# A fused attention and mixture chain on one core: late weight places, the softmax denominator moved, tails transposed for every batch

## The edit

- Two more weight places (late) behind the two of from_rows. They are loaded after the tails' slot sums. The pieces of places 20 and 21 are exchanged with the late ones, so pieces 44 and 45 are loaded during attention and pieces 20 and 21 late; 18 pieces instead of 20 are loaded into used places.
- The order of w_in's four buffers in memory is reversed, and its loads wait for 48, 52 and 56 used pieces instead of 52.
- The denominator: its matmul goes behind the tails' slot sums and writes another bank, w_fold holds only w_last, and e_inv scales the rows of the first layer as they are copied from PSUM (ACT and DVE). relu comes after the scaling.
- The tails of all batches are turned by transposes to partitions 0 to 63, and the copy out of PSUM moves those of batches 1 and 3 to partitions 64 to 127 (before, a matmul with the identity wrote these). The exponentials of the tails are turned once and copied twice.
- VectorE copies rows (0, 1) ahead of its reciprocal of p_inv instead of behind it. GpSimd's memset of ht_m waits for 24 used pieces instead of si_full. Four semaphores become one, zeroed.

```
--- before.py
+++ after.py
@@ -116,14 +116,17 @@
     STAGED = 8
     FROM_X = 9
     FROM_ROWS = 2
-    PLACES = PRE + STAGED + FROM_X + FROM_ROWS
+    LATE = 2
+    LATE_FIRST = 20
+    PLACES = PRE + STAGED + FROM_X + FROM_ROWS + LATE
     RELOADED = 2
     STAGED_ORDER = (0, 1, 2, 3, 4, 7, 5, 6)
     places = ([at(f"pre{p}", [P, PIECE], PRE_AT + 4 * PIECE * (PRE - 1 - p)) for p in range(PRE)]
               + [at(f"staged{i}", [P, PIECE], SLOT_AT + 4 * PIECE * i) for i in STAGED_ORDER]
               + [at(f"from_x{i}", [P, PIECE], 4 * PIECE * i) for i in range(FROM_X)]
-              + [at(f"from_rows{i}", [P, PIECE], STEM + 4 * PIECE * i) for i in range(FROM_ROWS)])
-    w_in_sb = [at(f"w_in{n}", [P, KD, BANK], PRE_AT + 4 * PIECE * 15 + 4 * KD * BANK * n) for n in range(FF // BANK)]
+              + [at(f"from_rows{i}", [P, PIECE], STEM + 4 * PIECE * i) for i in range(FROM_ROWS)]
+              + [at(f"late{i}", [P, PIECE], STEM + 4 * PIECE * (FROM_ROWS + i)) for i in range(LATE)])
+    w_in_sb = [at(f"w_in{n}", [P, KD, BANK], PRE_AT + 4 * PIECE * 21 - 4 * KD * BANK * n) for n in range(FF // BANK)]
 
 
     wo_hi = at("wo_hi", [P, NF, DM], 0, F32R)
@@ -225,9 +228,15 @@
         PIECES = 4 * 2 * E
         LEAD = 3
 
+        def piece_first_in(place):
+            if LATE_FIRST <= place < LATE_FIRST + LATE:
+                return place + PLACES - LATE - LATE_FIRST
+            if place >= PLACES - LATE:
+                return place - PLACES + LATE + LATE_FIRST
+            return place
+
         def place_of(p):
-
-            return p if p < PLACES else p - PLACES + RELOADED
+            return piece_first_in(p) if p < PLACES else p - PLACES + RELOADED
 
         def piece(p):
             return places[place_of(p)][:, :]
@@ -248,7 +257,7 @@
 
         def x_full(b, t):
             bank = x_tile(b, t) % 3
-            return ps[:, bank, :] if t < QT - 1 else ps[rows_of(b % 2), bank, :]
+            return ps[:, bank, :] if t < QT - 1 else ps[rows_of(0), bank, :]
 
         def logits_bank(b):
             return (TAIL_LOGITS, 3, 6, 3)[b]
@@ -268,8 +277,7 @@
 
 
         l_full, l_neg_ready, l_saved, e_done = sem("l_full"), sem("l_neg_ready"), sem("l_saved"), sem("e_done")
-        c_zeroed, fold_ready, s_weighed, s_added, s_ready = (
-            sem("c_zeroed"), sem("fold_ready"), sem("s_weighed"), sem("s_added"), sem("s_ready"))
+        zeroed, s_weighed, s_added, s_ready = sem("zeroed"), sem("s_weighed"), sem("s_added"), sem("s_ready")
         xn_full, xn_copied_a, xn_copied_v = sem("xn_full"), sem("xn_copied_a"), sem("xn_copied_v")
         et_full, et_copied, s_full, s_copied = sem("et_full"), sem("et_copied"), sem("s_full"), sem("s_copied")
         all_neg_ready, all_turned, row_ready, ref_turned = sem("all_neg_ready"), sem("all_turned"), sem("row_ready"), sem("ref_turned")
@@ -280,7 +288,7 @@
         c_hi_ready, c_ready = sem("c_hi_ready"), sem("c_ready")
         piece_loaded = [sem(f"piece_loaded{i}") for i in range(PLACES)]
         piece_used, h1_copied_a, h1_copied_v = sem("piece_used"), sem("h1_copied_a"), sem("h1_copied_v")
-        sum_ident_ready, si_zeroed, ht_zeroed = sem("sum_ident_ready"), sem("si_zeroed"), sem("ht_zeroed")
+        inv_ready, sum_ident_ready = sem("inv_ready"), sem("sum_ident_ready")
         cs_full, cs_ready_a, cs_ready_v = sem("cs_full"), sem("cs_ready_a"), sem("cs_ready_v")
         ht_full, htm_ready = sem("ht_full"), sem("htm_ready")
         sot_full, sot_ready, so_half = sem("sot_full"), sem("sot_ready"), sem("so_half")
@@ -362,7 +370,7 @@
                 if n > 0:
                     turn_sums(n - 1)
                 if 4 <= n < 4 + PRE:
-                    load_piece(n - 4)
+                    load_piece(piece_first_in(n - 4))
 
 
             sp.wait_ge(scores_ready, NT * HEADS)
@@ -377,6 +385,10 @@
             sp.wait_ge(s_full, B)
             for i in range(FROM_ROWS):
                 load_piece(PRE + STAGED + FROM_X + i)
+            sp.wait_ge(s_full, B + 1)
+            sp.wait_ge(s_added, B - 1)
+            for i in range(LATE):
+                load_piece(LATE_FIRST + i)
             for p in range(PLACES, PIECES):
                 sp.wait_ge(piece_used, place_of(p) + 1)
                 load_piece(p)
@@ -390,12 +402,14 @@
                 sp.dma_start(wo_raw[:, 2 * i:2 * i + 2, :],
                              w_out[2 * P * i:2 * P * i + 2 * P, :].rearrange("(t p) d -> p t d", p=P)).then_inc(wo_loaded[i], 16)
 
+            sp.wait_ge(piece_used, 48)
+            load_w_in(0)
             sp.wait_ge(piece_used, 52)
-            load_w_in(0)
             load_w_in(1)
             load_w_out(0)
             load_w_in(2)
             load_w_out(1)
+            sp.wait_ge(piece_used, 56)
             load_w_in(3)
             for i in range(2, NF // 2):
                 load_w_out(i)
@@ -473,9 +487,9 @@
 
 
             pool.wait_ge(scores_ready, NT * HEADS)
-            nc.gpsimd.memset(si_m[:, :, :], 0.0).then_inc(si_zeroed, 1)
+            nc.gpsimd.memset(si_m[:, :, :], 0.0).then_inc(zeroed, 1)
             pool.wait_ge(neg_free, HEADS)
-            nc.gpsimd.memset(c_nat[:, :, :], 0.0).then_inc(c_zeroed, 1)
+            nc.gpsimd.memset(c_nat[:, :, :], 0.0).then_inc(zeroed, 1)
             pool.wait_ge(w_ready, 1)
             pool.wait_ge(s_copied, 1)
             nc.gpsimd.tensor_scalar(s_all[:, :], s_sb[:, 0, :], w_exp[:, 0:1], None, ALU.mult).then_inc(s_added, 1)
@@ -485,8 +499,8 @@
             pool.wait_ge(s_added, 2)
             pool.wait_ge(s_copied, B - 1)
             nc.gpsimd.tensor_tensor(s_all[:, :], s_all[:, :], s_sb[:, 2, :], ALU.add).then_inc(s_added, 1)
-            pool.wait_ge(si_full, 1)
-            nc.gpsimd.memset(ht_m[:, :, :], 0.0).then_inc(ht_zeroed, 1)
+            pool.wait_ge(piece_used, LATE_FIRST + 4)
+            nc.gpsimd.memset(ht_m[:, :, :], 0.0).then_inc(zeroed, 1)
 
             def low_w_out(t):
                 pool.wait_ge(wo_hi_ready, t + 1)
@@ -706,11 +720,7 @@
                 n = x_tile(b, QT - 1)
                 wait_x(n - 3)
                 for f in range(KD):
-                    out, x = ps[rows_of(b % 2), n % 3, P * f:P * f + P], x_t[:, PAIRS * b + f, P * (QT - 1):SQ]
-                    if b % 2 == 0:
-                        mm = pe.transpose(out, x, ident[:])
-                    else:
-                        mm = pe.matmul(out, x, ident[:], start=True, stop=True)
+                    mm = pe.transpose(ps[rows_of(0), n % 3, P * f:P * f + P], x_t[:, PAIRS * b + f, P * (QT - 1):SQ], ident[:])
                 mm.then_inc(xn_full, 1)
 
             def turn_e(b):
@@ -722,9 +732,7 @@
 
             def turn_e_tails():
                 pe.wait_ge(e_done, B + 1)
-                pe.transpose(ps[rows_of(0), 7, 2 * P:3 * P], e_sb[:, P * B:P * B + QLAST], ident[:])
-                pe.matmul(ps[rows_of(1), 7, 2 * P:3 * P], e_sb[:, P * B:P * B + QLAST], ident[:], start=True,
-                          stop=True).then_inc(et_full, 1)
+                pe.transpose(ps[rows_of(0), 7, 2 * P:3 * P], e_sb[:, P * B:P * B + QLAST], ident[:]).then_inc(et_full, 1)
 
             def slot_sums(b):
                 if b == 0:
@@ -776,10 +784,9 @@
             by_token(B - 1, 3)
             tail_by_token(B - 1)
             slot_sums(B - 1)
+            slot_sums_of_tails()
             pe.wait_ge(mass_ready, 1)
-            pe.wait_ge(fold_ready, 1)
-            pe.matmul(ps[:, 6, P + 1:P + 2], fold[:, :], e_mass[:, 0:1], start=True, stop=True).then_inc(den_full, 1)
-            slot_sums_of_tails()
+            pe.matmul(ps[:, 2, 0:1], fold[:, :], e_mass[:, 0:1], start=True, stop=True).then_inc(den_full, 1)
 
 
             pe.wait_ge(fold_w_ready, 1)
@@ -1074,10 +1081,11 @@
             copy_rows(B - 1, 3)
 
             act.wait_ge(piece_used, PIECES // 2)
+            act.wait_ge(inv_ready, 1)
             for h in range(2):
                 nc.scalar.activation(h_sb[:, HALF_BLOCK * h:HALF_BLOCK * h + HALF_BLOCK], ps[:, 4, HALF_BLOCK * h:HALF_BLOCK * h + HALF_BLOCK],
-                                     ACT.Copy).then_inc(h1_copied_a, 1)
-            act.wait_ge(ht_zeroed, 1)
+                                     ACT.Copy, scale=e_inv[:, :]).then_inc(h1_copied_a, 1)
+            act.wait_ge(zeroed, 3)
             for h in range(2):
                 act.wait_ge(ht_full, h + 1)
                 nc.scalar.activation(own_columns(ht_m[:, FT // 2 * h:FT // 2 * h + FT // 2, :]), by_slot(ht_bank(h), FT // 2),
@@ -1217,7 +1225,7 @@
                                     ALU.add).then_inc(sum_ident_ready, 1)
             dve.wait_ge(sum_ident_ready, 1)
             nc.vector.tensor_copy(fold[:, :].rearrange("p (g s) -> p g s", s=SLOTS),
-                                  sum_ident[:, :].unsqueeze(1).to_broadcast([P, P // SLOTS, SLOTS])).then_inc(fold_ready, 1)
+                                  sum_ident[:, :].unsqueeze(1).to_broadcast([P, P // SLOTS, SLOTS]))
```

(33 more changed lines are left out.)

8 lines of the change are left out of this document (2 added, 6 removed).

## What the kernel has to compute

```
# 1: attention of pooled queries, B=4, H=8, S=1152, D=64
q_pool = q.reshape(B, H, S // 2, 2, D).mean(axis=3)
scores = q_pool @ k^T / sqrt(D)
attn   = exp(scores - max) / (sum + 1e-9)
x      = (attn @ v) as [B * 576, 512]            # 2304 tokens

# 2: soft mixture of 8 experts with 4 slots each (32 slots), hidden 1024
logits = x @ phi                                  # [2304, 32]
d = exp(logits - logits.max(0)); d /= d.sum(0) + 1e-9       # over tokens
slot_input = d.T @ x                              # [32, 512]
slot_out[e] = relu(slot_input[e] @ w1[e]) @ w2[e] # w1[e] 512x1024, w2[e] 1024x512
c = exp(logits - logits.max(1)); c /= c.sum(1) + 1e-9       # over slots
x = c @ slot_out                                  # [2304, 512]

# 3: dense layer with a gate, hidden 2048
h = x @ w_in
g = where(h >= 1, h, where(h <= -1, 0, (h + 1) ** 2 / 4))
out = g @ w_out
```

## Where the time went without the edit

| what | value |
|---|---|
| time, median of 3 runs | 760.86 us (760.49 to 762.92) |
| the profiled execution | 762.43 us, its span 760.3 us |
| TensorE (PE) busy | 733.7 us, 97% |
| VectorE (DVE), ScalarE (ACT), GpSimd (POOL) busy | 481.8, 395.5, 477.3 us |
| granted TensorE clock | 0.999 of full speed |
| HBM traffic | 75.94 MB read, 4.79 MB written |
| SyncE queue (q1) | 80.83 MB |

### One profiled run, no edit

How to read it: one execution, slowest core, us unless ns; L and a number is a source line. 1 busy time by engine, 2 the same in 40 slices (tenths; PEclk the granted TensorE clock), 3 DMA queues, 4 the chain that set the end, 5 groups by cost and what they waited for, 6 DMA issues and landing times.

```text
span 760.3 us, 16912 instructions
## 1 busy us (share of the span) xinstructions
PE 733.7 (97%) x6414; PEld 546.3 (72%) x6414; DVE 481.8 (63%) x763; ACT 395.5 (52%) x784; POOL 477.3 (63%) x399
## 2 busy tenths in 40 slices
PE   4999999999999999999999999998999999999996
PEld 2777777777777767777777776433678888888885
DVE  7677676776776767767767656432895545555551
ACT  1466565664655646656566453212765444444442
POOL 1568878788787887887878872300784444444442
PEclk9999999999999999999999999999999999999999
DMA  3232334434435344343443218799501010101011
GB/s 100 66 90 72 109 104 128 127 93 131 117 96 149 98 136 118 95 141 105 137 117 92 77 23 324 253 376 386 191 1 42 0 43 0 41 0 41 1 41 42
DMA packets 51621, 81.82 MB, mean 108 GB/s; under 512 B 14556, under 2 KB 20572, under 8 KB 51548
## 3 DMA queue, kind: packets, MB, share of 16 engines
q1 hardware_dynamic: 51548, 80.83, 35.0%
HBM read 75.94 MB, written 4.79 MB: 106 GB/s over the span
## 4 chain that ended last, share of the span: by engine, by line
PE 84%; POOL 6%; DVE 4%; issue 3%; DMA 2%; ACT 1%; SPq 0%; POOLq 0%; DVEq 0%; ACTq 0%
PE ps L621 17%; PE ps L915 8%; PE ps L916 8%; PE ps L914 8%; PE ps L598 7%; PE ps L566 6%; PE ps L600 5%; PE ps L602 5%; PE ps L604 5%; POOL p_sum L460 4%; PE ps L632 3%; PE ps L531 2%; PE ps L904 2%; PE ps L802 2%; PE ps L536 2%
## 5 line engine op out<-in xcount | busy, mean ns | idle before, releaser
L460 POOL TENSOR_TENSOR p_sum<-p_sum,probs 128x576 f32<-128x576 f32 x158 | 234.7, 1485 | 23.2 <-ACT probs L985 0.9
L1248 DVE TENSOR_REDUCE mx<-ps 128x2 f32<-128x1024 f32 (+1 forms) x160 | 189.6, 1218 | 80.5 <-PE ps L566 78.4
L985 ACT ACTIVATE probs<-ps 128x576 f32<-128x576 f32 x288 | 183.9, 652 | 40.4 <-PE ps L604 25.2
L499 POOL TENSOR_TENSOR g_lo<-g_buf,g_hi 128x384 fp32r<-128x384 f32 x96 | 101.9, 1064 | 99.3 <-ACT g_hi L1144 99.3
L621 PE MATMUL ps<-probs,v_sb 128*64 128x288 f32 x1152 | 146.8, 409 | 0.1
L621 PEld LDWEIGHTS ps<-probs,v_sb 128*64 128x64 f32 x1152 | 79.8, 137 | 56.2 <-issue 5.2
L1474 DVE SCALAR_TENSOR_TENSOR v_buf<-u_buf 128x384 f32<-128x384 f32 x96 | 61.0, 636 | 87.0 <-ACT u_buf L1137 86.3
L914 PE MATMUL ps<-wo_hi,g_hi 128*128 128x512 f32 x288 | 112.9, 392 | 1.1 <-POOL g_lo L499 1.0
L916 PE MATMUL ps<-wo_lo,g_hi 128*128 128x512 f32 x288 | 113.2, 393 | 0.0
L915 PE MATMUL ps<-wo_hi,g_lo 128*128 128x512 f32 x288 | 112.9, 392 | 0.0
L1137 ACT ACTIVATE u_buf<-ps,half 128x384 f32<-128x384 f32 x96 | 55.7, 582 | 93.1 <-PE ps L904 93.1
(11 more groups left out here) (202 smaller groups left out, 1087.1 us busy)
## 6 DMA issues: line engine op xcount, KB each, us to landing
pre<-in_moe_w SPq DMA_DIRECT2D x45, 512.0 KB, 5.2
k_raw<-in_k SPq DMA_DIRECT2D x32, 288.0 KB, 4.0
v_sb<-in_v SPq DMA_DIRECT2D x32, 288.0 KB, 3.5
q_raw<-in_q SPq DMA_DIRECT2D x32, 256.0 KB, 2.6
from_x<-in_moe_w SPq DMA_DIRECT2D x9, 512.0 KB, 4.6
out<-o_stage SPq DMA_DIRECT2D x36, 128.0 KB, 2.3
p_inv<-inv_dram SPq DMA_DIRECT2D x62, 72.0 KB, 2.6
staged<-in_moe_w SPq DMA_DIRECT2D x8, 512.0 KB, 6.6
```

What stands on the lines that cost most here:

```text
L460: nc.gpsimd.tensor_tensor(total, total, probs[:, u, :], ALU.add).then_inc(probs_added, 1)
L985: nc.scalar.activation(dst, ps[:, b0:b0 + 2, 0:HALF], ACT.Exp, scale=SCORE_SCALE).then_inc(exp_done, 1)
L1248: top = nc.vector.tensor_reduce(mx[0:w, NC * t:NC * t + 2], ps[0:w, b:b + 2, :], AX.X, ALU.max)
```

## On the chip

The edit hardly moved the run time (-0.42%).

Against the kernel before on the same chip the changed kernel takes 0.9958 of the time, 95% interval 0.9948 to 0.9969, about 3.2 us less. The medians of nine runs each, with the lowest and the highest, are 758.80 us (758.01 to 759.23) and 762.22 us (760.49 to 762.92). The spans of the two profiled executions are 757.0 and 760.3 us.

The account below looks back on a forecast made before the run. The prediction took the weight transfer queue's last unbroken stretch to set the end: -1.3 us for the filled gap, -1.6 for its earlier start, under 0.2 of cost, sum -2.7 us, giving 758.2 us, range 756.4 to 760.4.

Parts of the forecast that it names:

- an earlier start of the last stretch of transfers: Between attention and the experts: the stretch begins when the last tail is turned; tails, exponentials and row order together give -1.6 us.
- TensorE's work ahead of the experts is worth nothing by itself: Denominator ahead of the first expert: its cost is worth nothing by itself; the queue's last unbroken stretch and its gaps count.
- The gap: Weight queue at 491 and 495 us, where reloads begin: some 500 KB lacking, filled by the two late pieces, -1.3 us.
- The tails: TensorE after attention: two odd tails as transposes save about 1.0 us, the dropped turn of the exponentials about 0.2.
- Rows (0, 1) ahead of the reciprocal: VectorE's copy order after attention: copying these rows earlier gains 0.4 us, as the last head's division still waits for the reciprocal.
- The cost of the exchange: Pieces 20 and 21, due at the sixth expert: their exchange and extra VectorE copies cost under 0.2 us.
- A rival forecast: Copies hold the stretch's start, delayed pieces stall the sixth expert 3 us: 763.5 us; slower by over 0.3% had chance 0.06.

## Afterwards

### Why the prediction was right: the transfers set the end, but by other sizes

The forecast was 758.2 us, 2.7 us below the 760.86 us then known of the kernel before, from 1.3 us for a filled gap and 1.6 us for an earlier start of the last stretch of transfers, less 0.2. Measured were 758.8 us and a ratio of 0.9958, 3.2 us less (2.4 to 4.0). The direction and the mechanism held; the sizes held in part by luck. In the 1.6 us a step with the wrong sign (0.4 us of gain forecast, 0.2 us of cost found) and a step that was too small (1.2 us forecast, 1.67 found) nearly cancelled. And the kernel before took 762.22 us in the nine runs beside the changed one, 1.4 us above the 760.86 from which the forecast counted down.

**The main cause.** The weight queue sets when the last expert is done, and it now starts its last stretch 1.47 us earlier and no longer runs dry in it. That start is the first issue behind the turning of the last tail. With the tails and the turn of their exponentials put back alone, it came 1.67 us later and the ratio was 0.9980 instead of 0.9958, so 1.7 us of the gain were gone. The hole (137 and 233 GB/s in the stretches from 491 and 495 before, 414 and 387 now) is filled by the two late places, two more 512 KB weight buffers that are loaded ahead of the reloads into used places. They alone, added to the kernel before, made it 0.9982 of its time, 1.4 us less (0.7 to 2.0); the change without them made it 0.9972, which leaves 1.1 us for them. In the profiles, from the first issue of that stretch to the last expert's last piece, the two kernels without the late places (the one before and the change without them) take 39.53 and 39.46 us, and four of the five with them 37.43, 37.67, 37.27 and 37.59. So the profiles show 1.9 to 2.1 us, some 0.2 of which are given back further on (below), and the times 1.1 to 1.4. The profiles may overstate it: that of the change without the late places is of the slowest of its seven executions, 1.2 us above their median.

Why the queue ran dry can be estimated. In the kernel before five pieces stood in it, 2.62 MB, which at about 400 GB/s last 6.5 us, and the first reload was issued 6.84 us after the first of them (489.81 for 482.97). With the two late pieces it is 3.67 MB, 9.2 us, and the latest first reload of any kernel with them came after 7.82 us.

**That TensorE's work ahead of the experts is worth nothing by itself** was said, and is shown where the late places are present. With the denominator put back ahead of the first expert, that expert started 0.67 us later, the time stayed at 0.9958, within 1 us either way, and the queue's stretch was no longer (37.27 us). In the run with the tails put back, where the granted clock fell to 1.2 GHz in the first layer, that layer took 15.64 us instead of 13.94 and the stretch grew by 0.16 us. Without the late places, where 6.84 us already stood against 6.5, this was not tried.

**The gap** was put at 500 KB, 1.3 us, from the dips between 491 and 496. From the start of the last stretch to the last piece the queue moved 14.12 MB at 373 GB/s before and 13.85 MB at 389 GB/s after:

```profile
484.60:522.46 37.86, 35.17 (x290) 11.55 (x290) 9.40 (x21) 3.31 (x7) 2.02 (x1) 1.00 1.03 373
```

```profile
483.40:519.01 35.61, 33.51 (x291) 11.74 (x283) 9.68 (x23) 3.49 (x7) 2.02 (x1) 1.00 1.05 389
```

These two rows are the stretches of the kernel before and of the changed one. At 389 GB/s the 14.12 MB would have taken 36.3 us, so the holes cost 1.56 us, close to the 1.3 of the forecast. The other 0.27 MB, 0.7 us, are bytes behind the last piece. The stretch holds 25 pieces, 13.11 MB, in either kernel; the rest is mostly the third stage's weights, already moved while the last piece was not yet complete, about 1.0 MB before and 0.74 MB after. The Trainium skill states what a piece has to wait for (DMA: Bandwidth & Descriptors, Why a DMA increments its semaphore by 16 and not by 1): a transfer runs on up to 16 engines that finish independently, and only the full count of 16 says that all its data has landed. The traces agree as far as they go, as bytes behind the last piece had moved in every kernel. Without late places 14.12 and 14.13 MB had moved by then, with them 13.83 to 13.95 MB. But in one profile with late places and no hole (the copy of rows (0, 1) put back behind the reciprocal) it was 14.19 MB, and the stretch took 38.29 us. So these 0.7 us can come and go without a hole, and it stays open whether they belong to the change.

**The tails** were put at 1.2 us, with 1.0 for two matmuls turned to transposes and 0.2 for half the turn of the exponentials. Put back alone they cost 1.67 us at the first issue of the stretch. Each odd tail gave 0.58 us (1.02 to 0.44 us for the first) instead of the 0.5 assumed, and the turn of the tails' exponentials 0.36 us, the whole of its row and not half. The row was one matmul that vanished whole; the transpose beside it had, and kept, a row of its own. That makes 1.52 us. The other 0.15 us lie in the turn of exponentials right behind the first odd tail: it has 0.26 us in the chain behind a tail turned by matmul and 0.11 us behind one turned by transpose. The chain of the kernel before, then of the changed one:

```profile
470.67 1.02 PE ps L713 x8
471.69 0.26 PE ps L721
```

```profile
470.99 0.44 PE ps L723 x4
471.43 0.11 PE ps L731
```

**Rows (0, 1) ahead of the reciprocal** were put at a gain of 0.4 us. This step was wrong: in the traces the order costs 0.20 us, too little for the times to tell. TensorE did wait 1.17 us for that copy before, and that wait went. It came back as a wait of 1.23 us for the last head's division, which needs the reciprocal and stands behind the same VectorE work in either order. Copied early, the tile is not ready when VectorE gets to it, so VectorE waits 0.16 us and the division starts 0.26 us later. TensorE before, then in the changed kernel:

```profile
465.61 0.63 PE L711 MATMUL ps<-ident,x_t 128*64 128x128 f32 x4 [1.17 <-DVE x_nat L1355]
```

```profile
467.90 1.06 PE L745 MATMUL ps<-x_nat,e_nat 128*32 128x512 f32 x8 [1.23 <-DVE x_t L1362]
```

**The cost of the exchange** of pieces 20 and 21 was put under 0.2 us. The sixth expert found them in time: nothing in the first layer, 13.94 us in both kernels, waited. From the moment TensorE started on the last expert's last piece to the end of the span, the four profiles with late places that were just named took 237.95 to 238.02 us, and the two without 237.80 and 237.78. About 0.2 us are given back there. Where was not traced.

A rival forecast had the kernel end at 763.5 us: the copies hold the start of the stretch, and pieces 20 and 21 come late and stall the sixth expert. Neither came.

### What to carry to other kernels

When a stretch ends in one long wait for transfers, treat the queue as the engine to be scheduled: look for the start of its last unbroken run and for the holes in it, and let TensorE's order matter only where it releases an issue. Compare how long the bytes in the queue last with how long the next issue takes to come. Here two more buffers that come free a little ahead of the reloads closed a hole for 1.1 to 1.4 us in the times (1.9 to 2.1 in the profiles), and with the hole closed 0.67 us taken off the path to the first expert bought nothing that was measured. Before a size is read from one profile, see where that execution lies among the others of its kernel. And when an operation is moved ahead of a slow one to free its reader, follow the reader to its next wait: if that one stands behind both operations, nothing is won.

### What the hardware showed

A VectorE operation on 5 elements of each partition took 0.76 us instead of 0.17, in the changed kernel's timeline:

```profile
481.95 1.27 POOL L501 TENSOR_TENSOR s_all<-s_all,s_sb 128x512 f32<-128x512 f32 x1
...
482.48 0.76 DVE L1404 TENSOR_TENSOR e_mass<-e_sum,w_exp 128x5 f32<-128x5 f32 x1
```

GpSimd's addition ends at 483.22 and the small product at 483.24. In the kernel before, with the late places alone and with the tails put back, it started after the addition had ended and took 0.17 us; with the denominator put back it overlapped and took 0.76 us again. The Trainium skill has the rule (SBUF — State Buffer, Who interferes with whom): a VectorE instruction with two SBUF inputs contends with a GpSimd instruction that reads SBUF, over ports that are locked to one of the two at a time. The trace agrees with it, as both inputs of the product and those of the addition lie in SBUF: the product ended 0.02 us after the addition. Time won by starting such an operation earlier was lost again here, on a path that the transfers hid.

The transfer rate had one steady value, 383 to 391 GB/s in most stretches of 1 us of the changed kernel from 493 on. While TensorE's clock stood at 1.2 GHz, in the run with the tails as before, it was 383 to 410 GB/s (the stretches from 488 to 491).
